# Names' table tile-innermost in 16 bits, and a reordered hand-over to the first expert

### What does this kernel compute?

```python
def _moe_ref(x, w_gate, w1, w2) -> np.ndarray:
    ...
    cap = N // E
    logits = x @ w_gate
    flat = logits.flatten()
    order = np.argsort(-flat)
    ...
    for idx in order:
        tok, e = (int(idx) // E, int(idx) % E)
        if assigned[tok] >= 0 or counts[e] >= cap:
            continue
        assigned[tok] = e
        counts[e] += 1
    ...
    for e in range(E):
        mask = assigned == e
        h = np.maximum(x[mask] @ w1[e], 0.0)
        out[mask] = h @ w2[e]
    return out.astype(np.float32)

def _moe2_ref(x, w_in, w_out) -> np.ndarray:
    h = x @ w_in
    relu6 = np.clip(h + 3.0, 0.0, 6.0)
    g = h * relu6 / 6.0
    return (g @ w_out).astype(np.float32)
```

### What does the change do?

The table `at_q` has its tiles innermost now. It is compared with `grid`, a constant of 128 x 12 bf16 numbers for each partition that GpSimd writes after the attention, and with `q_of` in bf16 where `q_f` was fp32. `send_names` takes a tile's weights with a stride of 24 elements. The product of the totals goes ahead of that of the places within a tile, each with its own semaphore. Ahead of the first expert, the ids are taken before the first weight split. The gathers of the three tiles have a semaphore each, and the first rows are transposed tile by tile. The filler is 17 matmuls of 512 columns, where it was 22 of 384.

```diff
@@ attention, gpsimd
             pipelined(2, step)
+            tables.set_grid(pool)
...
-WARM = 22
+WARM = 17
...
+    def set_grid(self, pool):
+        pool.iota(self.grid[:, :, :], [[1, 128], [0, TILES // 2]], base=0, channel_multiplier=0,
+                  allow_small_or_imprecise_dtypes=True).then_inc(self.grid_set, 1)
...
-        at_q = sb("at_q", [128, TILES, 128], BF16)
-        above = at_q[:, 0:TILES // 2, :].rearrange("p t (h j) -> p (t h) j", h=2)
+        at_q = sb("at_q", [128, 128, TILES], BF16)
+        above = at_q[:, 0:J, :].rearrange("p j t -> p (j t)").rearrange("p (t j) -> p t j", j=J)
...
-        q_f, t_f = sb("q_f", [128, TILES]), sb("t_f", [128, TILES])
+        q_of, t_f = sb("q_of", [128, TILES], BF16), sb("t_f", [128, TILES])
...
@@ body, gpsimd
-                pool.wait_ge(moved, 96 * e + 48)
+                for t in range(ET):
+                    pool.wait_ge(arrived[t], 16 * e + 16)
+                wait(pool, scattered, 48 * e)
...
@@ vector
             def close(e):
-                dve.wait_ge(placed_ready, e + 2)
+                dve.wait_ge(totals_ready, e + 2)
...
             def assign(e):
+                dve.wait_ge(within_ready, e + 2)
...
-                dve.tensor_tensor(at_q[:, tiles, :], to_127[:, :].unsqueeze(1).to_broadcast(shape),
-                                  q_f[:, tiles].unsqueeze(2).to_broadcast(shape), ALU.is_equal).then_inc(names_ready, 1)
+                dve.tensor_tensor(at_q[:, :, tiles], grid[:, :, :], q_of[:, tiles].unsqueeze(1).to_broadcast([128, 128, TILES // 2]),
+                                  ALU.is_equal).then_inc(names_ready, 1)
...
+            dve.wait_ge(tables.grid_set, 1)
             close(-1)
             assign(-1)
             name(-1)
             name_q(-1, 0)
             name_q(-1, 1)
+            take_ids(-1)
             split(-1, 0)
-            take_ids(-1)
             split(-1, 1)
...
@@ tensor
-                pe.matmul(within, from_p[:, :], columns, start=True, stop=True)
-                pe.matmul(totals, ones[:, :], columns, start=True, stop=True).then_inc(placed_ready, 1)
+                pe.matmul(totals, ones[:, :], columns, start=True, stop=True).then_inc(totals_ready, 1)
+                pe.matmul(within, from_p[:, :], columns, start=True, stop=True).then_inc(within_ready, 1)
...
-                    last = pe.matmul(ids_ps, at_q[:, t, :], names[:, t, :, :].rearrange("p c t -> p (c t)"),
+                    last = pe.matmul(ids_ps, at_q[:, :, t], names[:, t, :, :].rearrange("p c t -> p (c t)"),
...
+            def transpose_first_x():
+
+                for t in range(ET):
+                    pe.wait_ge(arrived[t], 16)
+                    for k in range(KC):
+                        last = turn(t, k)
+                        if t == ET - 1:
+                            last.then_inc(xT_ready, 1)
...
             def transpose_x(e):
-                pe.wait_ge(moved, 96 * e + (144 if isinstance(e, int) else 96))
+                for t in range(ET):
+                    pe.wait_ge(arrived[t], 16 * e + 32)
...
             for i in range(WARM):
-                pe.matmul(mid[1], w_in[0][:, 0, 0:128], w_in[0][:, i % KC, 0:CAP], start=True, stop=True)
-            transpose_x(-1)
+                pe.matmul(ps[:, 1, :], w_in[0][:, 0, 0:128], w_in[0][:, i % KC, 0:512], start=True, stop=True)
+            transpose_first_x()
```

More of the change, by code:

```diff
@@ L514, in __init__ @@
         self.fill, self.limit = sb("fill", [128, E]), sb("limit", [128, E])
-        self.to_127, self.tile_no = sb("to_127", [128, 128], BF16), sb("tile_no", [128, TILES])
+        self.grid, self.tile_no = sb("grid", [128, 128, TILES // 2], BF16), sb("tile_no", [128, TILES])
         self.part_no, self.third_no = sb("part_no", [128, 1]), sb("third_no", [128, ET])
@@ L527, in __init__ @@
         self.three, self.zeros = sb("three", [128, 1]), sb("zeros", [PT, ET])
-        self.covered = ctx.enter_context(nc.semaphore("covered"))
+        self.covered, self.grid_set = ctx.enter_context(nc.semaphore("covered")), ctx.enter_context(nc.semaphore("grid_set"))
     def set(self, pool):
@@ L538, in set @@
         pool.iota(self.limit[:, :], [[CAP, E]], base=BASE + CAP, channel_multiplier=0, **iota)
-        pool.iota(self.to_127[:, :], [[1, 128]], base=0, channel_multiplier=0, **iota)
         pool.iota(self.tile_no[:, :], [[1, CHUNKS], [CHUNKS, B]], base=0, channel_multiplier=0, **iota)
@@ L599, in experts @@
         rank, one_to_J, not_run, fill, limit = tables.rank, tables.one_to_J, tables.not_run, tables.fill, tables.limit
-        to_127, tile_no, part_no, from_p, ones = tables.to_127, tables.tile_no, tables.part_no, tables.from_p, tables.ones
+        grid, tile_no, part_no, from_p, ones = tables.grid, tables.tile_no, tables.part_no, tables.from_p, tables.ones
         restart, shares, slot, waiting = tables.restart, tables.shares, tables.slot, tables.waiting
@@ L632, in experts @@
         ids_ps = ps[:, 4, 0:2 * ET]
-        moved = sem("moved")
+        arrived, scattered = [sem(f"arrived{t}") for t in range(ET)], sem("scattered")
         xT_ready, xT_hi, xT_lo = sem("xT_ready"), sem("xT_hi"), sem("xT_lo")
@@ L644, in experts @@
         above_ready, counted, full_ready, any_ready = sem("above_ready"), sem("counted"), sem("full_ready"), sem("any_ready")
-        cand_ready, placed_ready, names_ready, named = sem("cand_ready"), sem("placed_ready"), sem("names_ready"), sem("named")
+        cand_ready, names_ready, named = sem("cand_ready"), sem("names_ready"), sem("named")
+        totals_ready, within_ready = sem("totals_ready"), sem("within_ready")
         expert_lo, out_hi = sem("expert_lo"), sem("out_hi")
@@ L701, in gather @@
                 pool.indirect_dma_start(rows[:, t, :], None, x_dram, bass.IndirectOffsetOnAxis(gather_ids[:, t:t + 1], 0)
-                                        ).then_inc(moved, 16)
+                                        ).then_inc(arrived[t], 16)
             for b in range(B):
@@ L750, in body @@
                     pool.indirect_dma_start(out, bass.IndirectOffsetOnAxis(scatter_ids[:, t:t + 1], 0), rows[:, t, :], None
-                                            ).then_inc(moved, 16)
+                                            ).then_inc(scattered, 16)
             body(0, True, True)
@@ L755, in _ @@
             body(E - 1, False)
-            pool.wait_ge(moved, 96 * E)
+            pool.wait_ge(scattered, 48 * E)
         @block.scalar
@@ L928, in name @@
                 link(dve.tensor_scalar(slot_t[:, :], slot_i[:, :], 7, None, ALU.logical_shift_right))
-                link(dve.tensor_copy(q_f[:, :], slot_q[:, :]))
+                link(dve.tensor_copy(q_of[:, :], slot_q[:, :]))
                 link(dve.tensor_copy(t_f[:, :], slot_t[:, :]))
@@ L937, in name_q @@
                 tiles = halves[half]
-                shape = [128, TILES // 2, 128]
-                dve.tensor_tensor(at_q[:, tiles, :], to_127[:, :].unsqueeze(1).to_broadcast(shape),
-                                  q_f[:, tiles].unsqueeze(2).to_broadcast(shape), ALU.is_equal).then_inc(names_ready, 1)
+                dve.tensor_tensor(at_q[:, :, tiles], grid[:, :, :], q_of[:, tiles].unsqueeze(1).to_broadcast([128, 128, TILES // 2]),
+                                  ALU.is_equal).then_inc(names_ready, 1)
             def take_ids(e):
@@ L1069, in send_names, with turn @@
                         pe.wait_ge(names_ready, 2 * e + 3 + t // (TILES // 2))
-                    last = pe.matmul(ids_ps, at_q[:, t, :], names[:, t, :, :].rearrange("p c t -> p (c t)"),
+                    last = pe.matmul(ids_ps, at_q[:, :, t], names[:, t, :, :].rearrange("p c t -> p (c t)"),
                                      start=(t == 0), stop=(t == TILES - 1))
                 last.then_inc(named, 1)
+            def turn(t, k):
+                return pe.transpose(feat[k][:, t * PT:(t + 1) * PT], rows[:, t, k * 128:(k + 1) * 128], ident[:, :])
+            def transpose_first_x():
[5 more added lines that the diff above has]
+                            last.then_inc(xT_ready, 1)
             def transpose_x(e):
-                pe.wait_ge(moved, 96 * e + (144 if isinstance(e, int) else 96))
+                for t in range(ET):
+                    pe.wait_ge(arrived[t], 16 * e + 32)
                 for k in range(KC):
                     for t in range(ET):
-                        last = pe.transpose(feat[k][:, t * PT:(t + 1) * PT], rows[:, t, k * 128:(k + 1) * 128], ident[:, :])
+                        last = turn(t, k)
                     last.then_inc(xT_ready, 1)
```

### Where does the old version spend its time?

One profiled execution on the slowest core, in us unless ns is written; L12 is line 12 of the kernel. 1 busy time (PEld: TensorE's weight loads), 2 busy tenths in 40 slices (PEclk: granted clock), 3 DMA queues, 4 the chain that ended last, 5 costly groups with the idle time before them and its releaser, 6 DMA issues.

```text
span 863.3 us, 17327 instructions
## 1 busy us (share of the span) xinstructions
PE 800.1 (93%) x6242; PEld 756.2 (88%) x6242; DVE 598.3 (69%) x1125; ACT 356.6 (41%) x783; POOL 284.0 (33%) x305
## 2 busy tenths in 40 slices
PE   5999998238999999999999999999999999999997
PEld 4999987128989999999999999999999999999996
DVE  7999998787598558765866677667667765863211
ACT  4888886013434323423451344234423432343332
POOL 4344441011555213511351254025303530352133
PEclk9999999569999999999999999999999999999999
DMA  7566661033213102300220022012201310131000
GB/s 297 195 241 229 230 237 56 8 118 127 73 54 103 50 0 74 100 27 0 84 95 22 11 99 90 0 49 76 76 0 49 100 52 0 49 104 49 1 1 28
DMA packets 22407, 70.15 MB, mean 81 GB/s; under 512 B 2912, under 2 KB 9312, under 8 KB 22368
## 3 DMA queue, kind: packets, MB, share of 16 engines
q1 hardware_dynamic: 19296, 60.18, 20.0%
q0 software_dynamic: 3072, 9.44, 3.3%
HBM read 60.17 MB, written 9.44 MB: 81 GB/s over the span
## 4 chain that ended last, share of the span: by engine, by line
issue 40%; POOL 18%; PE 15%; DVE 5%; POOLq 2%; ACT 1%; DMA 0%; DVEq 0%; ACTq 0%
PE ps L1088 15%; POOL act_lo L736 13%; POOL out L750 3%; POOL rows L701 2%; DVE at_q L850 1%; POOLq L692 1%; DMA rows<-x_rows,gather_ids 0%; DVE at_q L939 0%; DVE got L908 0%; POOLq L735 0%; DVE cuts L847 0%; PE ps L1048 0%; ACT act_hi L805 0%; DVE w_lo L958 0%; DVE slot_add L911 0%
## 5 line engine op out<-in xcount | busy, mean ns | idle before, releaser
L736 POOL TENSOR_TENSOR act_lo<-gate,act_hi 128x384 fp32r<-128x384 f32 x128 | 143.9, 1124 | 366.2 <-ACT act_hi L805 365.8
L800 ACT ACTIVATE gate<-ps,three 128x384 f32<-128x384 f32 x128 | 74.5, 582 | 236.6 <-PE ps L1088 206.5
L1007 DVE SCALAR_TENSOR_TENSOR gate<-gate,ps 128x384 f32<-128x384 f32 x128 | 70.6, 552 | 99.2 <-ACT gate L800 96.1
L1088 PE MATMUL ps<-w_out_hi,act_hi 128*128 128x384 f32 x384 | 131.9, 343 | 6.9 <-POOL act_lo L736 6.0
L1088 PE MATMUL ps<-yT_hi,w_in_hi 128*128 128x384 f32 x384 | 132.7, 346 | 2.4 <-DVE yT_lo L1002 1.6
L1088 PE MATMUL ps<-yT_hi,w_in_lo 128*128 128x384 f32 x384 | 129.9, 338 | 0.0
L1088 PE MATMUL ps<-yT_lo,w_in_hi 128*128 128x384 f32 x384 | 129.5, 337 | 0.0
L1088 PE MATMUL ps<-w_out_hi,act_lo 128*128 128x384 f32 x384 | 128.8, 335 | 0.0
L1088 PE MATMUL ps<-w_out_lo,act_hi 128*128 128x384 f32 x384 | 128.5, 335 | 0.0
L786 ACT ACTIVATE act_hi<-ps 128x384 fp32r<-128x384 f32 x64 | 31.5, 492 | 142.2 <-PE ps L1088 141.3
L990 DVE SCALAR_TENSOR_TENSOR act_lo<-ps,act_hi 128x384 fp32r<-128x384 f32 x64 | 35.5, 555 | 78.2 <-ACT act_hi L786 78.2
(11 more groups left out here) (182 smaller groups left out, 1583.5 us busy)
## 6 DMA issues: line engine op xcount, KB each, us to landing
raw<-in_w SPq DMA_DIRECT2D x48, 512.0 KB
attn_wrk<-in_wrk SPq DMA_DIRECT2D x24, 770.5 KB, 4.5
attn_v<-in_v SPq DMA_DIRECT2D x24, 192.0 KB, 4.5
x_rows<-attn_x SPq DMA_DIRECT2D x24, 192.0 KB, 1.9
raw<-in_w_in SPq DMA_DIRECT2D x6, 512.0 KB
raw<-in_w_out SPq DMA_DIRECT2D x6, 512.0 KB
rows<-x_rows,gather_ids POOLq DMA_INDIRECT x24
out<-rows,scatter_ids POOLq DMA_INDIRECT x24
```

The source lines that it names most:

```text
L736: pool.tensor_tensor(act[1][:, (H1 + g) % 3, :], gate[:, g % 2, :], act[0][:, (H1 + g) % 3, :].bitcast(F32), ALU.subtract).then_inc(g_lo, 1)
L800: act_.activation(gate[:, g % 2, :], mid[g % 2], ACT.Relu, bias=three[:, 0:1]).then_inc(gate_relu, 1)
L1007: dve.scalar_tensor_tensor(gate[:, g % 2, :], gate[:, g % 2, :], 6.0, mid[g % 2], ALU.min, ALU.mult).then_inc(gate_ready, 1)
L1088: last = pe.matmul(out_, w, d, start=start and n == 0, stop=stop and n == len(passes) - 1)
```

### How fast was the old version?

| what | value |
|---|---|
| median of 3 runs | 863.33 us (861.86 to 865.3) |
| span of the profiled execution | 863.3 us |
| TensorE matmul busy | 800.1 us (93%) |
| VectorE busy | 598.3 us (69%) |
| TensorE waiting for GpSimd's act_lo, after 200 us | 6.0 us, 17 times |
| mean granted TensorE clock | 0.976 |

### What was expected?

Bound where the change acts: the hand-over from routing to the first expert (VectorE's linked steps, ids, gather, transposes). 863.3 - 1.9 - 1.2 = 860.2, plus 0.4 us for slower table loads: 860.6 us, range 858.0 to 863.8.

### Faster or slower?

Change in run time: +0.77%.

The changed kernel took 870.43 us (median of 4 runs, 869.71 to 871.61), the kernel before 863.6 us (median of 4): a ratio of 1.0077, 95% interval 1.0058 to 1.0095, 6.8 us slower. The span of its profiled execution is 868.8 us, 5.5 us above the one before.

The account below looks back on a forecast made before the run.

Parts of the forecast that it names:

- the term for slower loads of that table as weights: Names' matmuls on TensorE: 0.4 us added to the forecast for slower loads of the names' table.
- The rival: Names' matmuls: strided loads take twice 33 ns, 192 cost 6.4 us on TensorE, kernel near 867 us; slower by over 0.5%: 0.09.
- The compare at double pace: Two at_q compares on VectorE before the first expert: all operands 16-bit, 1.8 us of 3.43 us saved.
- In the loop it is worth next to nothing: Expert loop: TensorE is nearly always busy, so a shorter VectorE step buys little.
- The totals first, 0.3 us: Hand-over to the first expert: taking the totals first gives about 0.3 us.
- The ids ahead of the split, and a landing 2.4 us earlier: Hand-over: moving the 1.14 us split frees the gather, so its landing comes some 2.4 us earlier.
- the 1.9 us promised up to the first product: Hand-over from routing to the first expert: first product 1.9 us earlier.
- the last wait: Before the first take_x: VectorE's split moves only about 1.1 us, so VectorE replaces the gather as last wait.
- The clock, 1.2 us: First products: tile-wise transposes and nearer filler shorten the silence during the gather's 3.50 us, giving 1.2 us.

### Why was the prediction wrong?

**The main cause of the slowdown is the stride of the names' table.** The step that failed is the term for slower loads of that table as weights. The prediction gave it 0.4 us, and named as a rival that a strided load might take twice as long, 6.4 us in all; for any slowdown of over 0.5% it left a chance of 9%. The rival was right in kind and still too small: the 24 names' matmuls of an expert took 1.81 us where they took 0.76, 75 ns apiece instead of 32. TensorE has nothing to hide that behind and pays 1.05 us in each of the seven turns of the loop, 7.35 us. The kernel before with this table alone took 869.41 us; the whole change with the old table took 864.56 us; and the change with the tiles in pairs, a step of 2 elements in place of 24, took 862.37 us. The sign was wrong because a cost repeated seven times on the bounding engine was weighed as one of the small ones of the hand-over. There too it costs: in the whole change the gathers start 4.28 us after the first table compare, and with pairs 3.77 us.

**The compare at double pace: right.** It was read from an all-16-bit multiply, and the two compares (each writes a half of the table, 12 tiles) took 1.83 us for an expected 1.8. The Trainium skill, "VectorE: DVE Perf Modes", section "What auto-detection actually checks", asks for every tensor 16-bit with a step of one; the traces agree, down to an innermost run of two elements (0.95 us for a half). No run tried 16-bit operands in the old order of the table. Ahead of the first expert the compare is a real gain: alone, with the table in pairs, it brought 860.99 us, 0.9966 of the time before. In the loop it is worth next to nothing, as predicted: from the second turn on, a turn takes 82.71 us with the slow compare and 82.79 us with the fast one. Only in the first turn does a wait of TensorE of 0.7 us, on GpSimd just ahead of the names' matmuls, go with the slow compare. A much slower writer is another matter: 24 small compares, 5.6 us, made TensorE wait in every turn, and that kernel took 871.05 us.

**The totals first, 0.3 us: right.** From the last candidates to the first sum of places it takes 1.27 us instead of 1.53.

**The ids ahead of the split, and a landing 2.4 us earlier: wrong.** Counted from the first table compare, the landing did not move (12.08 us against 12.12). The prediction moved the gather and left its duration at 3.50 us. But the move also delays the first two splits, and each of them releases a weight load of 512 KB. So the gathers go out earlier and the loads later: the last gather went out 1.4 us behind the second load, where it had been 2.6 us, and took 5.02 us. With the ids moved ahead of the split and nothing else, the kernel took 865.08 us, 1.0017 of before, and the gather 5.04 us. In the version with pairs, the second load held until the rows were there made it 3.2 us from issue to use, and the split put back in front gave a gather of 3.50 us and a kernel of 860.53 us. So of the 1.9 us promised up to the first product 0.5 us came: 0.26 from the totals, and 0.26 from the first compare on (13.97 to 13.71 us). VectorE was not the last wait: it stood idle for 1.0 us before its first step on the rows. It became that only when the load was held and the rows did come early: the first step on them then waited for the split in front of it, and TensorE for that step, 1.8 us.

**The clock, 1.2 us: not obtained.** The granted clock from 196 to 204 us was 0.79 before and after. In the changed kernel TensorE was silent for 1.9 us between the first two tiles and for 1.0 us before the first product. Eight filler matmuls between the tiles, added to the version with pairs, held it at 1.00 in the profile, where the loop came 0.9 us earlier, and the kernel took 860.48 us instead of 862.37. So the size was plausible and the remedy too weak. The length of the silence alone doesn't settle it: the kernel before with the strided table alone kept the full clock over a silence of 2.1 us, and the changed kernel lost it over 1.9 us. Nor is it fixed for a kernel: the mean clock of the pairs varied from 0.974 to 0.978 between executions. What tips it stays open.

**The best versions** are the table in pairs with the split first (860.53 us, 0.9959 of before, 0.9941 to 0.9977), in pairs with filler between the tiles (860.48 us, 0.9966, 0.9953 to 0.9980) and in pairs with nothing else changed (860.99 us, 0.9966, 0.9954 to 0.9978), 3 us under the kernel before and 10 us under the change. They can't be told apart, and the last is by far the smallest edit.

### What carries over to other kernels?

A layout has a writer and a reader: before an axis is turned for the faster compare, price the engine that reads it, by its count and by whether it is the busy one. A step of two 16-bit elements served both here: the compare took 0.95 us for half the table as at a step of 24, and the loads 0.76 us as contiguous ones did. A transfer that is issued earlier has to be looked at for what it then runs beside: with the ids taken ahead of the split and nothing else changed, the gathers started 0.5 us earlier and the last took 1.5 us longer, since it came closer behind a large load.

### What did the runs show of the hardware?

- The cost of loading 128x128 bf16 weights grows with the step between them, but not in proportion to it. At a granted clock of 1.00, 24 loads with their small matmuls took 0.76 us at a step of 1 or 2 elements, 0.96 us at 4, 1.58 us at 12 and 1.81 us at 24.
- Loads at a step of 24 elements gained almost nothing from TensorE's clock: at a granted clock of 0.50 the 24 took 1.86 us, at 1.00 they took 1.81 us. Contiguous ones took 0.48 us for 12 at 0.50, and 0.76 us for 24 at 1.00.
- A two-input compare of 16-bit operands ran at the double pace with only two elements in the innermost run of each operand: 0.95 us in the median for 1,536 elements in a partition, where the one with an fp32 operand took 1.75 us.
- Small compares with a scalar, 128 elements each, took 0.23 us apiece in the loop (12 in 2.81 us).
- The last of three gathers of 128 rows took 3.5 to 3.9 us from issue to landing when it was issued 2.6 us behind the second of two weight loads of 512 KB (four kernels), 4.7 to 5.2 us when it was issued 1.4 us behind it (six kernels), and 3.2 us from issue to use with that load held back.
